# Token sums in four banks, first channel weights split in place, constants halved on ScalarE

## The diff under test

- The first token sums get four banks. The first four chunks of sum 0 stand ahead of the last chunk's `carries`; the first four chunks of sums 1 to 3 stand behind the attention's last `products`; then all four take chunk 4, and last chunk 5. Only the second sums wait for the whole token split.
- Two of the three pieces of `w_ch1` leave the staging buffers: they are loaded during attention into `ch1r`, which has the memory of their low part; ScalarE writes the high part, and GpSimd subtracts in place, behind the attention's loop and ahead of its other splits.
- The copies into `uc` for the first chunk and the two halvings go from VectorE to ScalarE, the halvings into the attention's loop.
- The third piece of `w_ch1` is unit 0 now. VectorE splits no unit.

```diff
+    raw_only = ExitStack()
+    ch1r = enter(raw_only, "ch1r", [P, 2, FF1])
+    raw_only.close()
     ch1l = enter(chmem, "ch1l", [P, 2, FF1], F32R)
...
+    TOK_HI = {1: (0,), 2: (1,), 3: (2,), 4: (3, 4, 5)}
     TOK_PARTS = {1: (0,), 2: (1,), 3: (2,), 4: (3,), 5: (4, 5)}
...
-    channel_units(w_ch1, ch1h, ch1l, FF1)
+    channel_units(w_ch1, ch1h, ch1l, FF1, ())
...
+    HID = WIDE + TURN[0:1]
...
+        sp.wait_ge(ma_ready, 9)
+        sp.wait_ge(w_turned, 3)
+        sp.dma_start(ch1r[:, 0, :], w_ch1[0:P, :]).then_inc(ch1_loaded[0], 16)
         for u, (parts, hi, lo, lo_up, n) in enumerate(units):
+            if u == 1:
+                sp.wait_ge(ks_ready, NC)
+                sp.wait_ge(v1_ready, NC)
+                sp.dma_start(ch1r[:, 1, :], w_ch1[P:2 * P, :]).then_inc(ch1_loaded[1], 16)
...
+        for k in range(2):
+            pool.wait_ge(ch1_hi, k + 1)
+            pool.tensor_tensor(ch1l[:, k, :], ch1r[:, k, :], f32(ch1h[:, k, :]), ALU.subtract).then_inc(ch1_lo, 1)
         attention_over(pool)
+        pool.wait_ge(ch1_lo, 2)
         for u in range(U_CH2):
-            if u not in DVE_UNITS:
-                split_unit(u)
+            split_unit(u)
...
+        def channel_hi(k):
+            act.wait_ge(ch1_loaded[k], 16)
+            act.activation(ch1h[:, k, :], ch1r[:, k, :], ACT.Copy).then_inc(ch1_hi, 1)
...
-            for part in TOK_PARTS.get(c, ()):
+            for part in TOK_HI.get(c, ()):
                 token_hi(part)
+            if c == NC - 3:
+                act.wait_ge(small_loaded, 32)
+                act.activation(brow[:, :], brow[:, :], ACT.Copy, scale=0.5).then_inc(halved, 1)
+                act.activation(gcol[:, :], gcol[:, :], ACT.Copy, scale=0.5).then_inc(halved, 1)
+            if c == NC - 2:
+                act.wait_ge(ma_ready, 9)
+                act.wait_ge(w_turned, 3)
+                channel_hi(0)
+                unit_hi(0)
+            if c == NC - 1:
+                channel_hi(1)
...
         attention_over(act)
-        for u in range(U_CH1 - 1):
-            unit_hi(u)
-
         for n in range(B * NTK):
             b, tk = divmod(n, NTK)
             act.wait_ge(wide_ready, n + 1)
-            act.activation(hth[:, tk, b, :], WIDE[n % 3][:, 0:CH], ACT.Relu).then_inc(hi_ready, 1)
-            if n == 1:
-                unit_hi(U_CH1 - 1)
+            act.activation(hth[:, tk, b, :], HID[n][:, 0:CH], ACT.Relu).then_inc(hi_ready, 1)
+        for n in range(TPC):
+            act.wait_ge(tokb_taken, n + 4)
+            act.activation(uc[:, n, 0:CH], Xt[:, n, :], ACT.Copy)
+            ins = act.activation(uc[:, n, CH:], Xt[:, n, 2 * P:CH], ACT.Copy)
+        ins.then_inc(uc_ready, 1)
...
-        unit_lo(1)
...
-            if n < TPC:
-                dve.wait_ge(tokb_taken, n + 4)
-                dve.tensor_copy(uc[:, n, 0:CH], Xt[:, n, :])
-                ins = dve.tensor_copy(uc[:, n, CH:], Xt[:, n, 2 * P:CH])
-                if n == TPC - 1:
-                    ins.then_inc(uc_ready, 1)
...
-        dve.wait_ge(small_loaded, 32)
-        dve.tensor_scalar(brow[:, :], brow[:, :], 0.5, None, ALU.mult).then_inc(halved, 1)
-        dve.tensor_scalar(gcol[:, :], gcol[:, :], 0.5, None, ALU.mult).then_inc(halved, 1)
...
+        def token_hidden(n, chunks):
+            b, tk = divmod(n, NTK)
+            cols = slice(tk * P, (tk + 1) * P)
+            if 0 in chunks:
+                if n < 2:
+                    pe.wait_ge(exp_ready, B * (NC - 1) + n + 1)
+                elif n == 2:
+                    pe.wait_ge(p_ready, B * (NC - 1) + 1)
+                else:
+                    pe.wait_ge(carried, NC)
+            bank = HID[n][:, 0:CH]
+            for c in chunks:
+                if c == NC - 1:
+                    pe.wait_ge(xl_last, b + 1)
+                else:
+                    pe.wait_ge(xl_ready, c + 1)
...
+            if c == NC - 1:
+                pe.wait_ge(split, TU // 2)
+                token_hidden(0, range(NC - 2))
             carries(c)
             if c:
                 products(c)
-        pe.wait_ge(split, TU)
...
-        for n in range(len(WIDE)):
-            token_hidden(n, range(NC - 1))
-        for n in range(len(WIDE)):
+        for n in range(1, B * NTK):
+            token_hidden(n, range(NC - 2))
+        for n in range(B * NTK):
+            token_hidden(n, (NC - 2,))
+        for n in range(B * NTK):
             token_hidden(n, (NC - 1,))
-        for n in range(len(WIDE), B * NTK):
-            token_hidden(n, range(NC))
...
+        pe.wait_ge(split, TU)
         pe.wait_ge(divided, B)
         for n in range(B * NC):
```

More of the change, by code:

```diff
@@ L242, in build @@
     xl_ready = sem("xl_ready")
+    xl_last = sem("xl_last")
     divided = sem("divided")
@@ L245, in build @@
     split = sem("split")
-    split_v = sem("split_v")
+    ch1_loaded = [sem(f"ch1_loaded{k}") for k in range(2)]
+    ch1_hi = sem("ch1_hi")
+    ch1_lo = sem("ch1_lo")
     wide_ready = sem("wide_ready")
@@ L303, in build, with channel_units @@
     units = []
-    def channel_units(src, hi, lo, n):
-        for k in range(2):
+    def channel_units(src, hi, lo, n, ks=range(2)):
+        for k in ks:
             units.append(([(0, P, src[k * P:(k + 1) * P, :])], hi[:, k, :], lo[:, k, :], None, n))
@@ L321, in build @@
     tile_units(w_out, woh, wol, ND, 1, CH)
-    DVE_UNITS = (1,)
     TU = NC
     TPART = 2 * FF1 // TU
-    U_CH1, U_CH2, U_IN, U_SG, U_OUT = 3, 6, 9, 12, 13
-    ACT_UNITS = (0, 1, 2, 3, 4, 5, 9, 10, 11, 12)
+    U_CH1, U_CH2, U_IN, U_SG, U_OUT = 1, 4, 7, 10, 11
+    ACT_UNITS = (0, 1, 2, 3, 7, 8, 9, 10)
     def stage_value(u):
@@ L331, in units_split @@
     def units_split(eng, count):
[L332 to L335, removed]
+        eng.wait_ge(split, TU + count)
     def wide_n(i, f):
@@ L690, in token_hi, with unit_hi @@
             act.activation(tokh[:, cols], raw_tok[:, cols], ACT.Copy).then_inc(raw_hi, 1)
+        def unit_hi(u):
+            parts, hi, lo, lo_up, n = units[u]
+            act.wait_ge(stage_loaded[u % 2], stage_value(u))
+            act.activation(hi, stage[:, u % 2, 0:n], ACT.Copy).then_inc(raw_hi, 1)
+        def channel_hi(k):
+            act.wait_ge(ch1_loaded[k], 16)
+            act.activation(ch1h[:, k, :], ch1r[:, k, :], ACT.Copy).then_inc(ch1_hi, 1)
         weights(0)
@@ L744, in _ @@
         turned(0, -KT, uh, slice(0, CK))
-        for u in range(U_CH1 + 1, U_CH2):
-            unit_hi(u)
+        unit_hi(U_CH1 + 1)
         def relu_hi(i, f):
@@ L764, in _ @@
             relu_hi(0, f)
+            if f == 0:
+                unit_hi(U_CH1 + 2)
         with act.Fori(0, NCK - 1) as i:
@@ L969, in _ @@
             dve.wait_ge(xh_ready, last + b + 1)
-            dve.tensor_tensor(xl[:, b, last, :], X[:, b, last, :], f32(xh[:, b, last, :]), ALU.subtract).then_inc(xl_ready, 1)
+            dve.tensor_tensor(xl[:, b, last, :], X[:, b, last, :], f32(xh[:, b, last, :]), ALU.subtract).then_inc(xl_last, 1)
         def lo_relu(dst, bank, hi, h):
@@ L975, in lo_relu @@
                                      op1=ALU.subtract).then_inc(wide_taken, 1)
[L977 to L982, removed]
-        unit_lo(1)
         for n in range(B * NTK):
             b, tk = divmod(n, NTK)
-            lo_relu(htl[:, tk, b, :], WIDE[n % 3][:, 0:CH], hth[:, tk, b, :], n)
+            lo_relu(htl[:, tk, b, :], HID[n][:, 0:CH], hth[:, tk, b, :], n)
         def turned(i, j0, h0, dst_h, dst_l, cols, ks=range(KT)):
@@ L1207, in products @@
             ins.then_inc(pv_ready, 1)
+        t1h, t1l, t2h, t2l = tok1(tokh), tok1(tokl), tok2(tokh), tok2(tokl)
+        def token_hidden(n, chunks):
[14 more added lines that the diff above has]
+                    pe.wait_ge(xl_ready, c + 1)
+                pe.matmul(bank, t1h[:, c, cols], xh[:, b, c, :], start=(c == 0), stop=False)
+                pe.matmul(bank, t1h[:, c, cols], xl[:, b, c, :], start=False, stop=False)
+                ins = pe.matmul(bank, t1l[:, c, cols], xh[:, b, c, :], start=False, stop=(c == NC - 1))
+            if c == NC - 1:
+                ins.then_inc(wide_ready, 1)
         pe.wait_ge(place_set, 2)
@@ L1290, in channel_terms @@
             return [(x, w) for w, x in terms] if data_first else terms
+        pe.wait_ge(ch1_lo, 2)
         units_split(pe, U_CH1)
```

## The computation

```python
# 1: recurrent attention, 2 x 8 heads, 768 steps, head size 40
for t in range(S):
    m_new = np.maximum(f_gate[:, :, t] + m, i_gate[:, :, t])
    f_stab, i_stab, m = np.exp(f_gate[:, :, t] + m - m_new), np.exp(i_gate[:, :, t] - m_new), m_new
    C = f_stab[..., None, None] * C + i_stab[..., None, None] * np.einsum('bhd,bhe->bhde', vt, kt)
    n = f_stab[..., None] * n + i_stab[..., None] * kt
    y[:, :, t] = sigmoid(o_gate[:, :, t]) * (C @ qt) / np.maximum(np.abs(n . qt), 1.0)
# 2: token mixing, then channel mixing
u = x + (np.maximum(x.transpose(0, 2, 1) @ w_tok1, 0) @ w_tok2).transpose(0, 2, 1)   # 768 -> 256 -> 768
x = u + np.maximum(u @ w_ch1, 0) @ w_ch2                                             # 320 -> 1536 -> 320
# 3: gated block
h = gelu(x @ w_in); u, v = h[..., :512], h[..., 512:]
v_s = np.einsum('ts,bsd->btd', w_sg, layernorm(v) * g_ln) + b_sg[None, :, None]
out = x + (u * v_s) @ w_out
```

## Baseline

| | us |
|---|---|
| median of 3 runs | 373.95 (372.74 to 375.89) |
| the profiled execution: its own time | 376.01 |
| the profiled execution: its span | 374.2 |
| TensorE matmuls busy | 335.3 (90%) |
| VectorE busy | 188.6 (50%) |
| GpSimd busy | 141.9 (38%) |
| ScalarE busy | 127.4 (34%) |
| in the chain that ended last: TensorE | 65% |
| in that chain: VectorE, ScalarE | 6% each |
| granted TensorE clock, mean of the span | 0.941 |

### One profiled run, no edit

One profiled execution on the slowest core, in us unless ns is written; L12 is line 12 of the kernel. 1 busy time (PEld: TensorE's weight loads), 2 busy tenths in 40 slices (PEclk: granted clock), 3 DMA queues, 4 the chain that ended last, 5 costly groups with the idle time before them and its releaser, 6 DMA issues.

```text
span 374.2 us, 8164 instructions
## 1 busy us (share of the span) xinstructions
PE 335.3 (90%) x3384; PEld 321.1 (86%) x3384; DVE 188.6 (50%) x363; ACT 127.4 (34%) x233; POOL 141.9 (38%) x175
## 2 busy tenths in 40 slices
PE   2778887579498999999999999998989999999997
PEld 2667776579397999999999999997879998899996
DVE  8775566553857322532242244117975336974332
ACT  6241335143232311421232033325991115971110
POOL 8634467752619001400410010741775222752330
PEclk9966669859889999999999999999999999999999
DMA  6996615226313200200020000220000100010002
GB/s 182 255 271 215 185 46 147 80 86 156 103 40 112 56 2 0 84 0 0 0 85 0 0 2 0 79 77 0 2 1 4 35 18 2 0 37 18 0 19 88
DMA packets 11551, 23.22 MB, mean 62 GB/s; under 512 B 1184, under 2 KB 7072, under 8 KB 11520
## 3 DMA queue, kind: packets, MB, share of 16 engines
q1 hardware_dynamic: 11520, 22.78, 20.5%
HBM read 20.81 MB, written 1.97 MB: 61 GB/s over the span
## 4 chain that ended last, share of the span: by engine, by line
PE 65%; ACT 6%; DVE 6%; issue 2%; DMA 1%; POOL 1%; SPq 0%; DVEq 0%; ACTq 0%; POOLq 0%
PE expo L1109 14%; PE score L1109 10%; PE head L1109 6%; PE head L1311 4%; PE head L1312 4%; PE head L1313 4%; PE gain L1109 2%; PE gain L1268 2%; PE expo L1362 2%; PE expo L1361 2%; PE expo L1363 2%; PE score L1311 2%; PE score L1313 2%; PE score L1312 2%; PE gain L1361 2%
## 5 line engine op out<-in xcount | busy, mean ns | idle before, releaser
L605 POOL COPY X<-x2c 128x960 f32<-128x960 f32 x4 | 3.9, 985 | 85.6 <-DVE x2c L1022 85.6
L1109 PE MATMUL expo<-uh,ch1h 128*128 128x384 f32 x96 | 32.8, 341 | 1.7 <-DVE hidl L974 1.7
L1109 PE MATMUL expo<-ul,ch1h 128*128 128x384 f32 x96 | 32.1, 335 | 0.0
L750 ACT ACTIVATE hidh<-expo 128x384 fp32r<-128x384 f32 x32 | 15.7, 492 | 46.4 <-PE expo L1109 46.4
L974 DVE SCALAR_TENSOR_TENSOR hidl<-expo,hidh 128x384 fp32r<-128x384 f32 x32 | 17.8, 557 | 24.9 <-ACT hidh L750 24.9
L1311 PE MATMUL head<-ch2h,hidh 128*128 128x320 f32 x96 | 30.2, 314 | 0.0
L1313 PE MATMUL head<-ch2h,hidl 128*128 128x320 f32 x96 | 29.7, 309 | 0.0
L1312 PE MATMUL head<-ch2l,hidh 128*128 128x320 f32 x96 | 29.6, 309 | 0.0
L632 POOL TENSOR_TENSOR gtl<-tmp,gth 128x384 fp32r<-128x384 f32 x14 | 14.5, 1039 | 30.5 <-ACT gth L815 30.5
L1021 DVE TENSOR_TENSOR x2c<-head,X 128x320 f32<-128x320 f32 x8 | 3.9, 492 | 34.8 <-PE head L1313 34.8
L1109 PE MATMUL expo<-uh,ch1l 128*128 128x384 f32 x64 | 21.4, 335 | 0.0
(11 more groups left out here) (296 smaller groups left out, 1068.9 us busy)
## 6 DMA issues: line engine op xcount, KB each, us to landing
stage<-w_sgT_dram SPq DMA_DIRECT2D x3, 768.0 KB, 4.4
kr<-kn_dram SPq DMA_DIRECT2D x6, 320.0 KB, 3.3
vr<-vn_dram SPq DMA_DIRECT2D x6, 320.0 KB, 4.3
X<-on_dram SPq DMA_DIRECT2D x6, 320.0 KB, 5.7
kt<-kT_dram SPq DMA_DIRECT2D x12, 160.0 KB
qt<-qT_dram SPq DMA_DIRECT2D x12, 160.0 KB
stage<-w_ch_dram SPq DMA_DIRECT2D x3, 640.0 KB, 4.1
out_dram<-yo SPq DMA_DIRECT2D x12, 160.0 KB, 1.8
```

What stands on the lines that cost most here:

```text
L750: act.activation(hidh[:, f, :], WIDE[wide_n(0, f) % 3][:, 0:CK], ACT.Relu).then_inc(hi_ready, 1)
L1109: ins = pe.matmul(bank, a, x, start=(n == 0), stop=(n == len(terms) - 1))
```

## Measured

The kernel now needs 3.4% less time.

The changed kernel takes 361.49 us (median of 4 runs, 360.51 to 363.29) against 374.73 us (372.74 to 375.89) for the kernel before on the same chip: a ratio of 0.9658, with a 95% interval of 0.9602 to 0.9715. That is 13.2 us less. The forecast was 359.5 us, with a range of 355.5 to 365.0 us.

The account below looks back on a forecast made before the run. TensorE was taken to set the end between attention and channel mixing, often idle or at half clock. Gains of 8.3, 4.0 and 2.0 us make 14.3; plus 1.5, less 1.3, gives 359.5 us, range 355.5 to 365.0.

Parts of the forecast that it names:

- the wait behind the copies and the half clock that followed: Between first token sum and first channel sum: removing TensorE's 4.27 us wait and 5.20 us at half clock saves 8.3 us.
- 2.0 us from the halvings: Channel sums: halving off VectorE gives back TensorE's 1.73 us wait, 2.0 us with the restart.
- first sums moved into idle time: Around attention's end: first sums fill the idle 1.84 us ahead of the carries and 2.11 us ahead of token sums, 4.0 us.
- a clock that recovers sooner: TensorE between attention and channel mixing: it stays busier, so its clock recovers sooner, 1.5 us more gain.
- early matmuls at half clock: Ahead of the carries: twelve matmuls may run at half clock and delay attention's end, 1.3 us taken off.
- the last term: First token sums: 4.0 us of filled idle time plus 1.5 us for the clock, less 1.3 us of delay, 4.2 us.
- weight splits stay off the path: Whole change: loads, weight splits and ScalarE's added work cost no time.
- the way to a slow result: Token sums: GpSimd's subtractions block VectorE's last low parts, half clock lasts; gain 2 us, 372 us; chance within 1% 0.04.

## Review

### Why the prediction was right

**The main cause.** The changed kernel takes 361.49 instead of 374.73 us mainly because TensorE no longer waits in the second token sums, and ahead of the fourth channel sum, for VectorE operations that GpSimd's subtractions hold up. The second sums went from 19.85 to 11.86 us and the rest behind them from 262.46 to 260.27 us, 10.2 of the 14.0 us that the stages show; 0.9 of these were a wait of another kind, told below. With the copies into `uc` and the halvings on ScalarE, and nothing else of the change, the second sums take 11.79 us and the kernel 366.39 us, against 376.44 us for the kernel before beside it. That VectorE's load is not the cause was shown by leaving these tiles on VectorE, but as sums that read one operand from PSUM in place of copies within SBUF: two sums beside GpSimd's subtractions took 0.49 and 0.21 us, where the copies had taken 2.14 and 2.89 us, and the second sums took 12.01 us (the kernel 369.73 us). The halvings were still held up there, and the rest stayed at 262.51 us; with them on ScalarE too it was 260.55 us.

The Trainium skill, "SBUF — State Buffer", section "Who interferes with whom", says that VectorE and GpSimd share a port pair as an exclusive lock: copies and `tensor_scalar` in a two-port mode, and VectorE operations with both inputs in SBUF (beside a GpSimd operation that reads SBUF), are shut out while GpSimd's instruction holds the pair, for the whole of it, while operations with one SBUF input at most outside those modes are not. These traces agree on each, though no view names the mode of a copy: a copy of 64 columns took 2.89 instead of 0.19 us, halving four columns took 2.89 instead of 0.16 us, two subtractions with both inputs in SBUF took 6.21 instead of 0.90 us, and the addition of a PSUM bank to X took 0.49 us beside GpSimd's work.

**Term by term.** The forecast took 8.3 us for the wait behind the copies and the half clock that followed (a granted clock of 0.50, 1.2 GHz), as the difference between the 32.3 us from the first token sum to the first channel sum and a need of 24 us. The second sums measured 8.0 us less: TensorE's idle time there fell from 5.25 to 0.06 us and its busy time from 14.60 to 11.80 us, at a granted clock of 1.00 where it had been 0.83. It took 2.0 us from the halvings; 2.2 us came. It took 4.0 us for first sums moved into idle time, 1.5 us for a clock that recovers sooner, and off again 1.3 us for early matmuls at half clock: 4.2 us; the first sums' stage shrank by 3.8 us. The stages thus sum to 14.0 us against 14.5 forecast, and the medians show 13.2 us.

That the sum came so close is in part luck. The rows behind the 8.3 us price the named wait and half clock at 6.5 us only (4.27 us idle, and 20 matmuls at 0.26 instead of 0.15 us). The rest that was measured is 0.6 us more of slow clock and 0.92 us of another wait: VectorE's first addition to X stood behind low parts whose high parts ScalarE wrote late, because a weight split ahead of them waited for its DMA until 92.33 us. This wait also stayed away in two runs of the kernel before in which only the copies, or the copies and halvings, were changed, so it came and went with the moment of that load.

**Where it was off.** Two steps were wrong, one that was put at nothing and one inside the last term, and the runs show where the rest of that term came from.

- The forecast said that weight splits stay off the path. GpSimd's two in-place subtractions (7.22 us) fell on VectorE's two last subtractions, which took 6.21 instead of 0.90 us, and TensorE idled 1.65 us for them. With GpSimd made to wait until VectorE had written these, they took 0.89 us and the stage 9.38 instead of 10.77 us: the change's own collision costs 1.4 us. The kernel's time does not show it (362.34 us), since in that execution attention's end came 1.4 us later after its last gains began, at half clock. The forecast had named this only in the way to a slow result, where it was to keep the half clock through both token sums; the granted clock stayed at 1.00 there.
- The forecast let the twelve matmuls ahead of the carries fill 1.84 us of idle time and delay attention's end by 1.3 us, 0.5 us net. They did run at half clock (0.27 us apart), and the carries started 1.5 us later, but then carries and products took some 1.5 us less, at a granted clock of 0.95 where it was 0.50 without the twelve; so attention ended 6.6 us after its last gains began with them, and as long after without them. The delay is not ruled out in general: with GpSimd made to wait, the gains too ran at half clock, and the same stretch took 8.0 us. With the twelve put back behind the products the first sums' stage took 11.55 us, so they are worth 0.8 us. More is lost to the collision above: without it and with the twelve in front the stage took 9.38 us, 2.2 us less.
- Most of the first sums' gain, 3.0 us, stays with the twelve put back behind the products: 1.9 us of idle time (2.29 us before, 0.39 us then) and 1.1 us of busy time, at a granted clock of 0.96 after 0.82, where the forecast had 1.5 us for the clock. It belongs to what is left of the reordering, where the first matmul follows the products at once in place of a 2.11 us wait for the token split. How much of it belongs to the fourth bank and how much to the weights loaded in place was not taken apart.

**Two parts that avoid the same collision.** With the copies and halvings put back on VectorE in the changed kernel, only one copy is held up (2.93 us), TensorE idles 2.15 us, and the second sums take 14.23 us. So moving them to ScalarE is worth 9 to 10 us by stages in the old schedule and 2.4 us in the new one, where GpSimd's splits stand elsewhere. The gains of the parts do not add up.

**What the medians leave open.** The profiled executions differ by 15.5 us, of which 2.26 us already stood between them at 31 us, in code that the change leaves alone. TensorE also shows a gap in the last but one products that no engine explains and that varied from none to 3.87 us over seven executions; its cause was not looked for. The times of one kernel scatter by 3 to 7 us here, so the stages of the trace compare better than totals. Each stage is read from one execution, but where kernels share the code it repeats: 11.86 us for the second sums in the changed kernel and in two of its variants. The first sums' stage of the old schedule does not repeat so well, with 14.59, 15.76 and 17.48 us, with attention's end against the token split and with the granted clock (0.82, 0.75 and 0.80); its gain of 3.8 us is therefore the least certain of the three.

### What to carry to other kernels

Before weighing what VectorE has to do, look at what GpSimd runs beside it: where a small copy or `tensor_scalar` from SBUF takes as long as GpSimd's instruction still has to run, the cure is a sum that reads PSUM in place of the copy, another engine, or another moment, and each of them gave most of the same gain here: the second sums took 12.01, 11.79 and 14.23 us where they had taken 19.85. A GpSimd instruction moved earlier takes its collisions with it, so check which two-input SBUF operations of VectorE will stand beside it in its new place. A small matmul group set into a wait pays little by itself, but the work behind it can run at a higher granted clock (0.95 after 0.50 for the carries and products here).

### What was not expected

- Four columns are enough to be held up: halving `gcol` (128x4) took 2.89 us beside two subtractions of 6.17 us together, and 0.16 us without one.
- VectorE and GpSimd took turns in the changed kernel when both had work queued: of VectorE's two held subtractions the first (79.31 us, 2.51 us long) ended at 81.8 us, just behind the end of GpSimd's first (81.5 us), and the second (81.7 us, 3.78 us long) only at 85.5 us, behind the end of GpSimd's second one (85.2 us). GpSimd's second one was 3.74 us long, its first 3.53 us.
- The half clock cost nothing where it fell on work that had been set into a wait: in the changed kernel the twelve early matmuls ran at a granted clock of 0.53, and it was 0.95 for the carries and products behind them. In another execution the gains ahead of the twelve were at half clock too, and attention ended 1.4 us later after they began.
